# Where the difference of two batches is formed in a rotated token mix: another order of seven products

**Trace summary.** The page is one execution under the profiler, slowest core; times in us unless marked ns, Lnnn a source line. Parts: engine busy times, 40 slices in busy tenths (PEclk is TensorE's granted clock), DMA queues, the critical chain, the costliest instruction groups (busy, mean ns, idle before and its releaser), DMA issues.

```text
span 552.3 us, 8634 instructions
## 1 busy us (share of the span) xinstructions
PE 522.2 (95%) x3292; PEld 472.5 (86%) x3292; DVE 287.1 (52%) x708; ACT 177.9 (32%) x452; POOL 225.2 (41%) x197
## 2 busy tenths in 40 slices
PE   7899999999999999999999999999976499999997
PEld 6788899888988999988999988887755499899997
DVE  7665856556565462222132222557757649961332
ACT  4563554343543421111111012566542236110110
POOL 5593300000000002999999993324554569300000
PEclk9999999999999999999999999999988699999999
DMA  6753144220320011266466346100221166545232
GB/s 199 247 196 113 39 150 150 82 89 2 88 65 20 1 51 64 80 230 259 174 192 261 138 201 244 70 1 0 58 57 41 44 174 187 167 132 174 83 115 87
DMA packets 27691, 65.27 MB, mean 118 GB/s; under 512 B 2816, under 2 KB 12032, under 8 KB 26112
## 3 DMA queue, kind: packets, MB, share of 16 engines
q1 hardware_dynamic: 27648, 64.70, 35.7%
HBM read 45.03 MB, written 19.66 MB: 117 GB/s over the span
## 4 chain that ended last, share of the span: by engine, by line
PE 79%; DVE 13%; issue 4%; ACT 3%; POOL 0%; DVEq 0%; ACTq 0%; POOLq 0%
PE bank L1240 12%; PE bank L1022 12%; PE bank L1002 11%; PE bank L1258 11%; PE bank L1744 9%; PE bank L1779 6%; PE bank L1541 5%; PE bank L570 4%; PE bank L533 3%; PE bank L550 3%; DVE z_lo L1673 1%; DVE zi_l L1673 1%; DVE frac L1501 1%; DVE apart L1525 1%; DVE frac L1499 1%
## 5 line engine op out<-in xcount | busy, mean ns | idle before, releaser
L1002 PE MATMUL bank<-xnT,w1h 128*128 128x256 f32 x384 | 73.0, 289 | 1.8 <-DVE xnT L957 1.8
L1240 PE MATMUL bank<-xnT,w1h 128*128 128x384 f32 x256 | 65.2, 335 | 0.0
L1002 PEld LDWEIGHTS bank<-xnT,w1h 128*128 128x128 f32 x384 | 59.7, 190 | 4.6 <-DVE xnT L957 2.0
L926 POOL TENSOR_TENSOR rstd<-rtmp,minus_half 128x2 f32<-128x2 f32 x6 | 4.2, 697 | 143.8 <-DVE rtmp L897 143.8
L1744 PE MATMUL bank<-ring,z_hi 128*128 128x384 f32 x192 | 51.6, 351 | 9.0 <-DVE x L1654 9.0
L1002 PE MATMUL bank<-xnT,w1l 128*128 128x256 f32 x192 | 54.1, 282 | 0.0
L486 ACT ACTIVATE sp_buf<-sp_buf,row_max 128x256 f32<-128x256 f32 (+1 forms) x96 | 46.0, 481 | 19.2 <-DVE row_max L430 19.2
L1221 ACT ACTIVATE hTh<-bank 128x384 fp32r<-128x384 f32 x32 | 15.5, 490 | 99.4 <-PE bank L1240 99.4
L1240 PEld LDWEIGHTS bank<-xnT,w1h 128*128 128x128 f32 x256 | 46.4, 188 | 0.6
L1744 PEld LDWEIGHTS bank<-ring,z_hi 128*128 128x128 f32 x192 | 36.5, 199 | 9.5 <-issue 9.3
L1201 DVE SCALAR_TENSOR_TENSOR hTl<-bank,hTh 128x384 fp32r<-128x384 f32 x32 | 17.6, 556 | 50.7 <-ACT hTh L1221 50.7
(11 more groups left out here) (161 smaller groups left out, 1243.7 us busy)
## 6 DMA issues: line engine op xcount, KB each, us to landing
ring<-tok_parts SPq DMA_DIRECT2D x42, 384.0 KB, 3.4
tok_parts<-tok_mixed SPq DMA_DIRECT2D x6, 1536.0 KB, 5.8
raw<-w SPq DMA_DIRECT2D x8, 1024.0 KB, 6.3
tok_parts<-tok_plain SPq DMA_DIRECT2D x6, 1152.0 KB, 5.2
tok_sb<-wtokT SPq DMA_DIRECT2D x6, 768.0 KB, 6.8
v_sb<-vwin SPq DMA_DIRECT2D x16, 256.0 KB, 3.0
k_sb<-kcols SPq DMA_DIRECT2D x16, 200.0 KB, 4.0
q_sb<-qT SPq DMA_DIRECT2D x24, 128.0 KB, 3.3
```

Source lines behind the costliest of these rows:

```text
L1002: last = nc.tensor.matmul(bank_of(n)[:, 0:AN], wt[q][:, d, f * P:(f + 1) * P], xnT[:, AT * c:AT * c + AT, low, d, :], start=(d, m) == orde ...
L1240: last = nc.tensor.matmul(h_bank[f % 2][:, 0:CN], wt[slot][:, d, fs], tokens(low, d), start=first, stop=(d == DC - 1 and wt is w1l))
```

**Old kernel.**

| what | value |
|---|---|
| time, median of 3 runs | 553.67 us (553.31 to 553.86) |
| profiled execution: time, span | 554.17 us, 552.3 us |
| TensorE busy | 522.2 us (95%) |
| VectorE, ScalarE, GpSimd busy | 287.1, 177.9, 225.2 us |
| mean granted clock of TensorE | 0.985 |
| 405 to 410 us: TensorE busy | 0.92 us of 5 |
| 410 to 415 us: granted clock | 0.66 |
| 430 to 435 us: TensorE busy | none |
| 435 to 440 us: granted clock | 0.50 |

**Task.**

```python
theta = x @ w_theta
zr, zi = x * cos(theta), x * sin(theta)
yr = einsum('ts,bsd->btd', w_tok_r, zr)
yi = einsum('ts,bsd->btd', w_tok_i, zi)
u = x + yr + yi
return u + maximum(u @ w_ch, 0.0)
```

**Modification.** Theta's weights are scaled by 1/(2 pi) on GpSimd when they are split, so theta comes in turns; the fraction is made in two VectorE passes instead of three, with the other sign, and the sine's scale takes the sign back. Of the second batch only the sine part is split during the rotation (`zi_h`, `zi_l`), where the difference `apart` was formed and split before. The difference is formed and split behind the rotation, ahead of the add of the second product; GpSimd's `turned` likewise comes behind all rotations. The products run in the order P2, P1, P3, P5, P6, P7, P4 instead of P2, P1, P5, P6, P3, P7, P4; P5's result is added to two blocks of x.

```diff
@@ GpSimd, weights of theta
+            step(nc.gpsimd.tensor_scalar(raw_theta, raw_theta, 1.0 / TWO_PI, None, ALU.mult))
             step(high(wth[:, :, :], raw_theta))
@@ products: part, bank, fresh, blocks, ends
-        PRODUCTS = [Product(1, 0, True, (0, 0), None), Product(0, 0, True, (0, 0), 0),
-                    Product(3, 1, True, (1, 1), None), Product(4, 0, False, (1, 0), None),
-                    Product(6, 1, False, (1, 0), 1), Product(5, 0, False, (1, 1), 2),
-                    Product(2, 0, False, (0, 1), 3)]
-        P2, P1, P5, P6, P3, P7, P4 = range(PARTS)
+        PRODUCTS = [Product(1, 0, True, [(0, 0)], None), Product(0, 0, True, [(0, 0)], 0),
+                    Product(6, 1, True, [(1, 0)], None), Product(3, 1, True, [(1, 0), (1, 1)], None),
+                    Product(4, 0, False, [(1, 0)], 1), Product(5, 0, False, [(1, 1)], 2),
+                    Product(2, 0, False, [(0, 1)], 3)]
+        P2, P1, P3, P5, P6, P7, P4 = range(PARTS)
@@ GpSimd
             for t in range(TT):
                 rotate(t)
-                if t > TILES:
-                    turn_by(t - 1 - TILES)
-            turn_by(TILES - 1)
+            for s in range(TILES):
+                turn_by(s)
@@ ScalarE, step t of the rotation
-            if t - 3 >= TILES:
-                s = t - 3 - TILES
-                act.wait_ge(apart_ready, s + 1)
-                nc.scalar.activation(apart_h[:, s, :], apart[:, s % 2, :], ACT.Copy).then_inc(apart_high, 1)
+            if TILES <= t - 2 < TT:
+                s = t - 2 - TILES
+                act.wait_ge(z_ready, t - 1)
+                nc.scalar.activation(zi_h[:, s, :], z_next[:, s, 1, :], ACT.Copy).then_inc(zi_high, 1)
@@ VectorE, step t: theta to a fraction (first pass; x2Tl(t) now comes between it and the last pass)
-                nc.vector.tensor_scalar(a, bank, 1.0 / TWO_PI, ROUND, ALU.mult, ALU.add).then_inc(round_step, 1)
-                dve.wait_ge(round_step, 2 * m + 1)
-                nc.vector.tensor_scalar(a, a, ROUND, None, ALU.subtract).then_inc(round_step, 1)
-                dve.wait_ge(round_step, 2 * m + 2)
-                nc.vector.scalar_tensor_tensor(f, bank, 1.0 / TWO_PI, a, ALU.mult,
-                                               ALU.subtract).then_inc(frac_ready, 1)
+                nc.vector.tensor_scalar(frac[:, s, 1, :], theta_bank[s][:, :], ROUND, None,
+                                        ALU.add).then_inc(round_step, 1)
...
+                nc.vector.scalar_tensor_tensor(frac[:, s, 0, :], frac[:, s, 1, :], ROUND, theta_bank[s][:, :],
+                                               ALU.subtract, ALU.subtract).then_inc(frac_ready, 1)
@@ VectorE, step t: of the second batch
-            (apart_l of t - 3, then the two passes of apart of t - 2)
+            elif t >= TILES + 3:
+                k = t - 3 - TILES
+                dve.wait_ge(zi_high, k + 1)
+                nc.vector.tensor_tensor(zi_l[:, k, :], z_next[:, k, 1, :], zi_h[:, k, :].bitcast(F32),
+                                        ALU.subtract).then_inc(zi_split, 1)
@@ VectorE, behind the rotation
             for t in range(TILES + 1, TT + 3):
                 rotation_vector(dve, t)
                 if t == TT:
                     add(P2)
+            for s in range(TILES + 1):
+                if s < TILES:
+                    apart_sum(s)
+                if s >= 1:
+                    apart_low(s - 1)
             add(P1)
+            add(P3)
             lows(turned)
             (wcl)
-            lows(zi)
             (u_low of block 0)
             add(P5)
             lows(across)
             add(P6)
+            (u_low of block 1)
             lows(back)
-            add(P3)
-            (u_low of block 1)
             outputs(0)
@@ TensorE
-            for j in (P2, P1, P5, P6, P3):
+            for j in (P2, P1, P3, P5, P6):
                 product(j)
             channels(0)
```

More of the change, by code:

```diff
@@ L1290, in program @@
         apart = placed("apart", 56, [P, 2, DM])
-        apart_h, apart_l = placed("apart_h", 32, [P, TILES, DM], F32R), placed("apart_l", 44, [P, TILES, DM], F32R)
-        zi_h, zi_l = placed("zi_h", 0, [P, TILES, DM], F32R), placed("zi_l", 12, [P, TILES, DM], F32R)
+        zi_h, zi_l = placed("zi_h", 32, [P, TILES, DM], F32R), placed("zi_l", 44, [P, TILES, DM], F32R)
+        apart_h, apart_l = placed("apart_h", 0, [P, TILES, DM], F32R), placed("apart_l", 12, [P, TILES, DM], F32R)
         frac = placed("frac", 148, [P, 2, 2, DM])
@@ L1330, in program @@
         out_stored = [sem(f"out_stored{s}") for s in range(2)]
-        Product = namedtuple("Product", "part bank fresh block ends")
-        PRODUCTS = [Product(1, 0, True, (0, 0), None), Product(0, 0, True, (0, 0), 0),
-                    Product(3, 1, True, (1, 1), None), Product(4, 0, False, (1, 0), None),
-                    Product(6, 1, False, (1, 0), 1), Product(5, 0, False, (1, 1), 2),
-                    Product(2, 0, False, (0, 1), 3)]
-        P2, P1, P5, P6, P3, P7, P4 = range(PARTS)
-        BLOCKS_OUT = [PRODUCTS[j].block for j in (P1, P3, P7, P4)]
-        ENDED_BY = [P1, P3, P7, P4]
+        Product = namedtuple("Product", "part bank fresh blocks ends")
+        PRODUCTS = [Product(1, 0, True, [(0, 0)], None), Product(0, 0, True, [(0, 0)], 0),
[3 more added lines that the diff above has]
+        P2, P1, P3, P5, P6, P7, P4 = range(PARTS)
+        ENDED_BY = [P1, P6, P7, P4]
+        BLOCKS_OUT = [PRODUCTS[j].blocks[0] for j in ENDED_BY]
         x2T_second = placed("x2T_second", 30, [P, DC, P])
@@ L1402, in store @@
                                  u_end[n % 2][:, e, :]).then_inc(out_stored[n % 2], 16)
-            for j in (P2, P1, P5, P6, P3, P7):
+            for j in (P2, P1, P3, P5, P6, P7):
                 load_parts(j)
@@ L1474, in rotation_scalar @@
                 nc.scalar.activation(frac[:, s, 1, :], frac[:, s, 0, :], ACT.Abs).then_inc(abs_ready, 1)
-                nc.scalar.activation(trig[:, s, 1, :], frac[:, s, 0, :], ACT.Sin, scale=TWO_PI)
+                nc.scalar.activation(trig[:, s, 1, :], frac[:, s, 0, :], ACT.Sin, scale=-TWO_PI)
                 act.wait_ge(abs_ready, m + 1)
@@ L1482, in rotation_scalar @@
                 nc.scalar.activation(z_hi[:, m, :, :], trig[:, m % 2, :, :], ACT.Copy).then_inc(z_high, 1)
-            if t - 3 >= TILES:
-                s = t - 3 - TILES
-                act.wait_ge(apart_ready, s + 1)
-                nc.scalar.activation(apart_h[:, s, :], apart[:, s % 2, :], ACT.Copy).then_inc(apart_high, 1)
+            if TILES <= t - 2 < TT:
+                s = t - 2 - TILES
+                act.wait_ge(z_ready, t - 1)
+                nc.scalar.activation(zi_h[:, s, :], z_next[:, s, 1, :], ACT.Copy).then_inc(zi_high, 1)
         def rotation_vector(dve, t):
+            m, s = t - 1, (t - 1) % 2
             if 1 <= t < TT + 1:
-                m = t - 1
-                s = m % 2
                 if m == 0:
@@ L1494, in rotation_vector @@
                     dve.wait_ge(mixed_stored, 16 * TILES)
-                f, a, bank = frac[:, s, 0, :], frac[:, s, 1, :], theta_bank[m % 2][:, :]
                 dve.wait_ge(theta_mm, m + 1)
@@ L1509, in rotation_vector @@
                                         ALU.subtract).then_inc(x2T_split, 1)
+            if 1 <= t < TT + 1:
+                dve.wait_ge(round_step, m + 1)
+                nc.vector.scalar_tensor_tensor(frac[:, s, 0, :], frac[:, s, 1, :], ROUND, theta_bank[s][:, :],
+                                               ALU.subtract, ALU.subtract).then_inc(frac_ready, 1)
             if 3 <= t < TILES + 3:
[L1511 to L1529, removed]
+                dve.wait_ge(z_high, t - 2)
+                nc.vector.tensor_tensor(z_lo[:, t - 3, :, :], trig[:, (t - 3) % 2, :, :],
+                                        z_hi[:, t - 3, :, :].bitcast(F32), ALU.subtract).then_inc(z_split, 1)
+            elif t >= TILES + 3:
[3 more added lines that the diff above has]
+                                        ALU.subtract).then_inc(zi_split, 1)
         def rotation_tensor(pe, t):
@@ L1606, in u_highs @@
                     if d == 0 and n == 1:
-                        act.wait_ge(y_mm, (P3 + 1) * DC)
+                        act.wait_ge(y_mm, (P5 + 1) * DC)
                     elif d == 0 and n >= 2:
@@ L1610, in u_highs @@
                     nc.scalar.activation(uTh[n % 2][:, d, :], u_end[n % 2][:, d, :], ACT.Copy).then_inc(u_high, 1)
-            for t in range(TILES + 1, TT + 3):
+            for t in range(TILES + 1, TT + 2):
                 rotation_scalar(act, t)
+            act.wait_ge(theta_mm, TT)
+            for s in range(TILES):
+                act.wait_ge(apart_ready, s + 1)
+                nc.scalar.activation(apart_h[:, s, :], apart[:, s % 2, :], ACT.Copy).then_inc(apart_high, 1)
             act.wait_ge(y_mm, (P1 + 1) * DC)
@@ L1618, in mixing_scalar @@
             act.wait_ge(ch_loaded, 16)
-            act.wait_ge(frac_ready, TT)
```

(49 more changed lines are left out.)

**Forecast.** TensorE was taken as the limit up to 370 us, then the rotation; 23 us of gains, less TensorE's wait before the fourth product and theta's scaling, gave net about -20.5 us: 533.0 us, range 527.0 to 542.0.

**After the run.** The kernel now needs 3.7% less time.

The changed kernel takes 533.39 us (median of 4, 532.73 to 533.83) against 553.76 us (553.31 to 553.97) for the kernel before on the same chip: a ratio of 0.9632, 95% interval 0.9615 to 0.9649.

A forecast was written before the change was run, and what follows sets the result against it.

The forecast's parts named there:

- one ring: Second-batch rotation step, 9.6 us: GpSimd's product, VectorE's difference and theta passes, x2Tl, ScalarE's four passes; three steps give back 12 us.
- What remains of a long step: Second-batch rotation step after the change: two GpSimd products of 1.5 us and about 2.5 us of ScalarE, estimated 5.5 us.
- The wait before the second product: TensorE's wait there, which hung behind the last difference, goes as well: some 6 us gained.
- The slow start: Second product's first 63 matmuls took 13.95 us, where 72 later take 12.48; about 3 us of this goes.
- The first-batch steps: Four steps from 373 us on, 5.9 us each in the chain, get about 0.5 shorter each: 2 us.
- The scaling: Scaling theta on GpSimd adds 2 us, mostly hidden.
- The difference as one piece ahead of the adds: Behind the rotation: 18 passes, some 20 us; with two adds ends near 29 us; TensorE waits 3 to 5 us before fourth product.
- The sum: Whole kernel: gains of 23 us, less the costs, net about -20.5 us, 533 us.
- The strongest way to slower: Rotation step keeps 9.6 us through GpSimd and its shared port; difference delays fourth product 3 us: 556 us; slower 0.05.

**Why the prediction was right, and where its terms were not.**

**Main cause.** The gain of 20.4 us comes mainly from a ring between VectorE and ScalarE in the second-batch rotation steps that the change opens. Before, VectorE split the difference (`apart_l`) only when ScalarE had copied it (`apart_h`) behind the sine and cosine of the same step, and the next step's theta passes and x2Tl stood behind that split on VectorE. A step took 9.6 us, while TensorE's own work for it is 5.3 us. The change splits the sine part instead, whose copy is a step old when VectorE asks for it, and the step is 5.3 us. With the kernel before left as it was but for making that split one step later, it took 541.44 us instead of 553.77: 12.3 us of the 20.4. From the other side, the changed kernel with the difference's two passes put back into each step took 535.32 us, and 548.79 when, besides, the copy was made a step later, so that VectorE waited for it within the step. Where the copy stands is worth 12.3 to 13.5 us, with no work added or removed.

It acts in two ways, which no run separates. VectorE waits (2.89 us in each long step before, 1.03 with the split a step later), and when the wait ends, its split and first difference pass fall beside GpSimd's products and take 1.36 and 1.77 us, against 0.68 and 0.69. The traces put 1.9 us of a step's 3.1 down to the wait and 1.2 to the passes in this pair of kernels, and 1.1 and 1.5 of 2.6 in the other. An estimate from them: without the lengthening the long step would have been some 9.6 - 1.8 = 7.8 us, still over TensorE's 5.3, so the ring is there without it.

The other 8.0 us, between 541.44 and 533.39, lie in two places. The second product begins 3.1 us earlier (419.92 against 423.06), although the changed kernel comes 3.0 us later to the long steps: with the split later a step still took 6.6 us, since the theta product waits for x2Tl and x2Tl stood behind three theta passes, and in the changed kernel x2Tl comes second. How much of that is the order and how much the missing passes was not tried. Behind the start of the second product the changed kernel is 5.0 us shorter.

**What bounds the stage: right in kind, one link wrong.** The prediction took the step as one ring, longer than TensorE's 5.3 us, and expected 4 us off each of three steps; the stretch from theta product 8 to 11 (one a step, counted from 0) got 10.7 us shorter, where 12 were forecast. But it put "GpSimd's product with the trig parts, VectorE's two difference passes" into the ring as work that is waited for. In the chains of the three kernels with a closed ring (the kernel before, the same with the shorter reduction of theta alone, and the changed one with the passes put back and the copy later) GpSimd's products stand at most once, on the way into the first long step, and never between two of the 9.6 or 7.9 us roundings. What GpSimd does to the ring is to lengthen VectorE's passes beside it: 1.77 us for the first difference pass (the prediction's 1546 ns is a mean over five, with one that ran by itself), and 0.68 to 0.69 in the changed kernel with the passes put back, where they fall into GpSimd's pauses. The Trainium skill, "SBUF — State Buffer", section "Who interferes with whom", says that a VectorE instruction with two SBUF inputs contends with a GpSimd instruction that reads SBUF; the trace agrees with that.

The prediction took the difference and its halves out of the ring together and did not say which of them opens it. The two passes do not: put back at their place, 1.4 us a step, they cost 1.9 us in all; VectorE had the room. What counted was in which step the copy before the split is made. The change moved that as well, because it splits another operand there, so the 12 us came out nearly right without their reason having been named, and that part is luck.

**What remains of a long step.** The prediction said 5.5 us once the difference is out, from GpSimd's and ScalarE's passes. It is 5.3, and TensorE sets it; GpSimd's products begin 4.9 us apart (401.40, 406.31, 411.20).

**The wait before the second product.** Forecast as 6 us given back; the stretch from the last theta product to the second product went from 11.3 to 3.1 us, so 8.2. TensorE's own wait there went from 9.03 to 1.02 us.

**The slow start.** Forecast as 3 us: right. Before, the 63 matmuls behind an empty stretch took 13.95 us, with a granted clock of 0.50 in the first 5 us (1.2 of 2.4 GHz), where 63 x 0.173 is 10.9; after, four products took 50.57 us, 0.65 over full speed.

**The first-batch steps.** Forecast as 2 us of gain, 0.5 in each of four steps: nearly right. From the start of theta product 4 to that of product 8 the kernel before took 23.7 us and the changed one 22.1. The gain is not spread evenly. The first two steps went from 5.8 and 6.0 us to 5.3; the last two only to 5.7, since there the chain goes over VectorE's split of z and ScalarE's copy. With three theta passes in the new order, which took 534.17 us in all, these two took 6.6 us each.

**The scaling.** Forecast as 2 us, mostly hidden: a large miss. It took 5.38 us and was not hidden, since token weights behind it on GpSimd gate VectorE's first rounding. Written with two operations it took 1.92 us and the kernel 528.43 us: 5.0 us lost. Mainly by it the stage up to theta product 8 ended 3.6 us later, where 2 us earlier were forecast. With the quick form product 8 ended at 395.53, 1.8 us earlier than the 397.31 before.

**The difference as one piece ahead of the adds.** Forecast: 20 us, adds done 29 us behind the start of the second product, TensorE waiting 3 to 5 us. The passes ran from 423.95 to 441.99, 18.0 us, and the two adds ended at 446.7, 26.8 us behind the start; VectorE frees one bank of an add at a time, TensorE needed only the first one, and it began its fourth product at 445.25, right behind the third. With that the 5.0 us saved behind the second product's start are the slow start (3), and two waits of the kernel before, 1.3 us ahead of its fifth product and 0.8 ahead of the first channel product, that the new order does not have; these two were left out of the forecast.

**The sum.** The terms do not add up to the net that was stated: 23 us of gain less a wait of 3 to 5 us, and the scaling, is 18 to 20, not 20.5. And 533.0 us forecast against 533.4 measured is closer than the terms deserve, which is luck. Up to theta product 8 the forecast had 5.6 us too much gain, and in the long steps 1.3. Against that stand 2.2 us more from the wait before the second product, about 4 us of a wait that did not come, and 2 us of old waits that were not counted.

**The strongest way to slower**, a step that keeps its 9.6 us through GpSimd, is not what happened: the step fell to 5.3 us. GpSimd did slow two passes of the long step, by 1.8 us together, but what closed the ring was a wait on ScalarE, and the change opened it.

The product order alone was not tried. The kernel before with its split later needs 114 us from the second product to the end, as the kernel before does, and the change 109: the new order and the absence of a slow start bring 5 us together.

**What to carry to other kernels.**

When a step of a software pipeline takes longer than the busy time of any of its engines, write down its chain once round: an engine that waits, within a step, for what another engine does at the end of that same step closes a ring of both. Taking the consumer one step later, or having the producer a step earlier, opens it with no change in the work; counting passes does not find it. Such a wait also settles which other engine's work the passes behind it run beside, and so how long they take. And look at what stands behind an added pass on a queue that is nearly free: here TensorE's wait came 40 us behind the added pass.

**What the hardware showed that was not expected.**

GpSimd's tensor_scalar on 128 x 2048 fp32 in place took 5.38 us with one operation (times a constant) and 1.92 us with two (times a constant, plus 0.0); the two-operation form that writes fp32r to another buffer took 1.92 us as well. All four traces with the one-operation form (the changed kernel and three of the runs) show 5.38.

How TensorE's granted clock followed its stops before the second product: in the changed kernel it waited 1.02 us, and the clock of the 5 us from 420 on was 1.00. With the difference's passes put back it waited 2.34 us, and the same 5 us had 0.73. With three theta passes and no scaling it waited 2.5 us and the same 5 us had 0.67. In the kernel before with its split a step later it waited 4.0 us; 420 to 425 us had 0.72 and 425 to 430 us 0.60. In the kernel before it waited 9.03 us, and the 5 us from 435 on had 0.50. A mean below 1.00 is a mixture of the full level, 2.4 GHz, and the half one, 1.2 GHz.
